# Attention, routed experts and a dense layer on one core: GpSimd issues the first gather before it splits two weight pieces

**Trace summary.** One profiled execution on the slowest core, in us unless ns is written; L12 is line 12 of the kernel. 1 busy time (PEld: TensorE's weight loads), 2 busy tenths in 40 slices (PEclk: granted clock), 3 DMA queues, 4 the chain that ended last, 5 costly groups with the idle time before them and its releaser, 6 DMA issues. The chain is left out here.

```text
span 1033.5 us, 20379 instructions
## 1 busy us (share of the span) xinstructions
PE 960.5 (93%) x5312; PEld 791.9 (77%) x5313; DVE 512.4 (50%) x1183; ACT 435.9 (42%) x1040; POOL 407.4 (39%) x609
## 2 busy tenths in 40 slices
PE   5999999999999338999999999994999999999998
PEld 4676677677677227888888888873999999999996
DVE  4677687778677668834748850000432121212121
ACT  4566677677667603433333333342332221212111
POOL 5576666666667234645546553324010100000000
PEclk8899999899999768999999999996999999999999
DMA  5343634543634248635536651103320100000000
GB/s 135 76 112 80 144 86 108 120 110 84 149 80 132 78 56 248 223 106 162 189 113 209 208 184 41 41 31 104 120 72 21 41 22 12 21 21 11 21 11 31
DMA packets 44241, 98.43 MB, mean 95 GB/s; under 512 B 13992, under 2 KB 17064, under 8 KB 44208
## 3 DMA queue, kind: packets, MB, share of 16 engines
q1 hardware_dynamic: 37168, 80.17, 28.2%
q0 software_dynamic: 3440, 11.27, 3.6%
q10 hardware_dynamic: 3600, 6.56, 1.6%
HBM read 81.90 MB, written 16.08 MB: 95 GB/s over the span
## 5 line engine op out<-in xcount | busy, mean ns | idle before, releaser
L668 PE MATMUL psO<-pT,v_sb 96*64 96x288 f32 (+2 forms) x576 | 129.5, 372 | 0.6 <-ACT pT L570 0.6
L343 POOL TENSOR_SCALAR decay<-cumrow,cumcol 96x96 f32<-96x96 f32 (+2 forms) x192 | 118.9, 619 | 25.0 <-DMA cumrow<-cum_dram 13.4
L540 ACT ACTIVATE prob<-negs,rowmin 96x96 f32<-96x96 f32 (+2 forms) x192 | 109.4, 570 | 38.7 <-DVE rowmin L411 36.9
L1106 POOL TENSOR_TENSOR m_h_low<-hT,m_h_high 128x512 fp32r<-128x512 f32 x50 | 79.2, 1606 | 103.4 <-ACT hT L1154 103.4
L668 PEld LDWEIGHTS psO<-pT,v_sb 96*64 96x64 f32 x576 | 76.6, 142 | 50.3 <-issue 7.9
L411 DVE CUSTOM_DVE_ANT_0 negs<-psS,decay 96x96 f32<-96x96 f32 (+2 forms) x192 | 96.3, 502 | 32.6 <-POOL decay L348 19.4
L651 PE MATMUL psT<-ident,prob 96*96 96x96 f32 x672 | 94.3, 257 | 6.1 <-DVE pT L461 5.4
L762 DVE TENSOR_TENSOR wexp_low<-raw,wexp_high 128x1024 fp32r<-128x1024 f32 x62 | 98.8, 1596 | 2.1
L1456 PE MATMUL o_psU<-x_high,wb_high 128*128 128x384 f32 x288 | 97.5, 339 | 0.0
L1458 PE MATMUL o_psU<-x_high,wb_low 128*128 128x384 f32 x288 | 96.3, 334 | 0.0
L1457 PE MATMUL o_psU<-x_low,wb_high 128*128 128x384 f32 x288 | 96.2, 334 | 0.0
(11 more groups left out here) (166 smaller groups left out, 1969.9 us busy)
## 6 DMA issues: line engine op xcount, KB each, us to landing
raw<-in_w SPq DMA_DIRECT2D x64, 512.0 KB, 4.6
qk_raw<-in_qk SPq DMA_DIRECT2D x64, 288.0 KB, 4.5
cumrow<-cum_dram SPq DMA_DIRECT2D x32, 216.0 KB, 4.1
ys_dram<-y ACTq DMA_DIRECT2D x25, 256.0 KB, 2.0
v_sb<-in_v SPq DMA_DIRECT2D x32, 144.0 KB, 2.1
x_dram<-xall SPq DMA_DIRECT2D x4, 1152.0 KB, 6.8
raw<-in_wf SPq DMA_DIRECT2D x6, 768.0 KB, 4.5
out_rows_dram<-out_rows SPq DMA_DIRECT2D x18, 256.0 KB, 2.0
```

The lines of the kernel that those rows point to most:

```text
L343: nc.gpsimd.tensor_scalar(decay[:, slot, 0:n], cumrow[:, p, 0:n], 1.0, cumcol[:, p, u:u + 1], ALU.mult, ALU.add).then_inc(decay_raw, 1)
L540: nc.scalar.activation(prob[:, u % 3, 0:n], negs[:, u % 3, 0:n], ACT.Exp, bias=rowmin[:, u % 3:u % 3 + 1], scale=-1.0, accum_out=rowsum[:, ...
L668: last = nc.tensor.matmul(psO[0:D, at:CW], v_sb[:, p, j, :], pT[c][:, j, at:CW], start=(j == 0), stop=(j == nj - 1))
L1106: nc.gpsimd.tensor_tensor(hl[:, half, :], hT[:, half, :], hh[:, half, :].bitcast(F32), ALU.subtract).then_inc(h_lo, 1)
```

**Starting point.**

| | before |
|---|---|
| time, median of 3 runs | 1033.94 us (1029.02 to 1035.24) |
| span of the profiled execution | 1033.5 us |
| mean granted TensorE clock | 0.957 |
| busy share PE / VectorE / ScalarE / GpSimd | 93% / 50% / 42% / 39% |
| gather of tile 0 issued by GpSimd | 371.91 us |
| first transpose of the experts' stage on PE | 377.17 us |

**Task.**

```python
# attention: 4 batches x 8 heads, 576 tokens, head size 64
scores = np.where(causal, -1e9, scale * q @ k.T + decay)
attn   = softmax(scores)
x      = (attn @ v).reshape(2304, 512)
# experts: 8 of them, d_ff 1024
logits     = normed(x) @ normed(expert_emb).T / tau
expert_idx = np.argmax(logits, axis=1)
gate_w     = softmax(logits)[np.arange(N), expert_idx]
for e in range(E):
    mask = expert_idx == e
    out[mask] = gate_w[mask, None] * (np.maximum(x[mask] @ w1[e], 0.0) @ w2[e])
# dense layer, d_ff 768
h   = np.maximum(np.maximum(x @ w1, x @ w2), x @ w3)
out = h @ w_out
```

**Modification.** GpSimd's block in routing changes order: the two splits now come after the gather. VectorE waits until these two pieces are split before it splits pieces 2 and 3, so that `pieces_split` still counts the pieces in their order.

```diff
             @block.gpsimd
             def _(pool):
-                for q in range(2):
-                    pool.wait_ge(d.pieces_high, q + 1)
-                    piece_low(nc.gpsimd, d, q, *expert_piece(d, 0, 0, q))
-
                 pool.wait_ge(tile_hot_ready, 1)
...
                 pool.wait_ge(d.now_ready, 1)
                 gather_rows(nc, d)
+
+                for q in range(2):
+                    pool.wait_ge(d.pieces_high, q + 1)
+                    piece_low(nc.gpsimd, d, q, *expert_piece(d, 0, 0, q))
 
             @block.vector
...
+                dve.wait_ge(d.pieces_split, 2)
                 for q in range(2, d.QW):
                     dve.wait_ge(d.pieces_high, q + 1)
                     piece_low(nc.vector, d, q, *expert_piece(d, 0, 0, q))
```

**After the run.** New time over old: 1.0063, so slower.

The changed kernel takes 1039.94 us (median of 4 runs, 1038.79 to 1040.77); the kernel before took 1032.81 us beside it. The ratio is 1.0063, 95% interval 1.0036 to 1.0090: some 7 us slower.

The account below looks back on a forecast made before the run. Routing was taken as a chain of small VectorE operations whose end releases the experts, with TensorE busy from expert 1's first product to the end. Sum: 1033.94 - 0.2 + 3 = about 1037 us, range 1031 to 1044.

Parts of the forecast that it names:

- the two stores: SyncE's stores of positions and gates, forecast to go out together near 374.5 us and overlap for the most part.
- the 4 us won: VectorE's chain in routing: without waiting for GpSimd, some 4 us shorter, gather issued near 368 us instead of 371.9.
- routing then ends near 376.5 us against 376.7: End of routing: GpSimd's moved split and VectorE's 2.29 us behind it take back the 4 us; experts' start hardly shifts.
- 0.2 us sooner: Start of the experts' stage: the small gain from routing's end, entered in the sum as -0.2.
- 4 us at SyncE: SyncE's reload of expert 1's weights: some 4 us later if the stores overlap for the most part.
- 3 us at TensorE: Part of expert 1's 4 us delay reaching TensorE, after 1.0 us of slack: 3 us.
- its rival: Stores one after the other: 10.3 us later at SyncE, about 1046 us; slower by over 1%, chance 0.17.
- SyncE's wait for them: SyncE reloads expert 1's weights only after both stores and two small loads; the path of the 3 us to TensorE.

**Why the prediction was right, and where it was not.**

**The time.** About 1037 us were forecast, within 1031 to 1044, as a small loss; 1039.94 us were measured, 7.1 us above the kernel before, where 3 us had been expected. The sign and its reason, the two stores side by side, were right. That the time fell inside the range is in part luck: the loss was more than twice the one forecast, and half of it came by a wait that the sum had at nothing.

**The main cause** is the store of the positions: 2304 single words, which SyncE may issue only after two weight loads that wait for GpSimd's splits. Moved behind the gather, the splits push it from 9.8 to 20.7 us after the first matmul of routing, beside the equal store of the gates. Together they held the DMA engines until 40.3 us after that matmul (32.9 before), and the second tile's gather and the remaining weight loads came in behind them. With the positions stored ahead of the weight loads and nothing else altered, so that splits and weight loads stayed as late, the kernel took 1035.48 us, 0.17% above the kernel before and not clear of noise. Holding back that one store in the kernel before, without any other part of the change, made it 1.00% slower. With both stores written as 96 runs of 96 bytes in the changed kernel, it took 1030.12 us, 0.40% less than before the change; the output stage then reads the words in the wrong order, so this shows the cost of the stores' form and is no kernel to use.

**What held: the 4 us won.** The prediction said that two small VectorE operations only waited for GpSimd and that the gather would be issued some 4 us sooner. They fell from 2.32 and 2.19 us to 0.35 and 0.17 us, and the gather went out 4.00 us sooner, measured from routing's first matmul. As forecast this was worth nothing by itself: the moved splits took the time back before routing ended, and TensorE's first transpose is released by the end of routing, not by the gather.

**The step that failed: "routing then ends near 376.5 us against 376.7".** The prediction put VectorE's last two pieces straight behind GpSimd's splits. It forgot that VectorE still had the gates' chain to run beside those splits. An addition on 24 elements that takes 0.16 us alone took 5.53 us, until the second split was over, and about 2 us of the gates' chain came after it. The 4.00 us won became 1.38 us lost at the gates' store, and the experts' stage began 1.66 us later instead of 0.2 us sooner. VectorE's last pieces account for 1.37 us of that; the rest fits SyncE, whose issue of the gates' store took 2.37 us instead of 0.32 us and ended at 374.52 us, after VectorE (374.33 us). The wait that the change adds on VectorE cost nothing: the splits ended at 370.04 us, and VectorE reached its pieces at 372.04 us. Letting the splits wait for the gates brought the addition back to 0.16 us and no time: with the positions stored first as well, the kernel took 1035.97 us, since the splits come ahead of VectorE's pieces either way.

The Trainium skill's page "SBUF — State Buffer", section "SBUF: two separate sides", says that VectorE and GpSimd share one pair of ports as an exclusive lock, which a VectorE operation needs in a 2-port mode or with two SBUF inputs, and that whichever starts first keeps it for its whole instruction while the other is fully blocked. The trace agrees that VectorE stood until the splits were over, 5.53 us in place of 0.16 us. It does not agree in the order: VectorE's addition is recorded 0.85 us ahead of the first split, and it waited for two of them.

**The term that was mis-sized: the two stores.** The prediction let them overlap for the most part, with 4 us at SyncE, for which it gave no working, and 3 us at TensorE. Side by side they took 15.9 and 17.9 us, where alone they took 10.3 and 11.9 us: the last landed 7.4 us later, of which 1.4 us is its later issue. That lies between the 4 us and the 10.3 us of its rival, one store after the other at about 1046 us.

**The path that was mistaken.** The prediction carried the stores' delay to TensorE through SyncE's wait for them and so through expert 1's weights alone. The larger part came through the second gather: TensorE waited 6.68 us for it, 3.00 us before; the prediction named this only beside its rival. Expert 1's weights added 2.39 us, and not by SyncE's wait alone: with that wait and the two small loads moved behind all weights, TensorE still waited 2.30 us. VectorE splits in order, and a weight load issued right behind the stores in the same queue landed 19 us after its issue (374.92 to 393.95 us), 9.9 us before the change. That the 2.39 us lie near the 3 us forecast by another path is luck.

**The sum of the 7.2 us, from the two traces:** 1.66 us late start; 0.58 us more for tile 0 up to that wait, with seven matmuls of 0.63 us (granted clock 0.50, the level of 1.2 GHz) instead of five, most of the others at 0.40 us (1.00, 2.4 GHz); 3.68 us more waiting for the second gather; 1.09 us back up to tile 2, 0.96 us of it in the next product, where one matmul took 0.63 us instead of six; 2.39 us waiting for expert 1's weights. That is the 7.22 us read at tile 2's first matmul. How the clock came to rise sooner in the second of these products was not tried.

**What to carry to other kernels.**

When work moves on one engine, follow the semaphores that it raises: the cost here came not from the moved work but from a small store that stood behind it in another engine's list. Here a store's cost lay in its number of pieces, not its bytes: 9 KB in single words held up a gather and 512 KB loads, and what else was in flight when it went out decided the price. The 4 us won on VectorE's chain were worth nothing here, because what was moved stood in the same chain again before the next stage started.

**What the runs showed of the hardware.**

- 9 KB in 2304 words of 4 bytes took 10.3 to 18.9 us to land; in 96 runs of 96 bytes it took 2.2 and 3.1 us. Two stores in single words issued 0.4 to 1.7 us apart took 19.3 to 20.0 us from the first issue to the last landing, not far from the 22.2 us of the two apart. The Trainium skill's page "DMA: Bandwidth & Descriptors", section "Why small descriptors are slow (HBM only)", gives each packet and each operation a fixed overhead beside its bytes; the runs agree in kind, 10.3 us at the least in single words against 3.1 us at the most in runs, for the same bytes; how large that overhead is they do not show.
- A gather of 128 rows issued while such stores were in flight reached TensorE only once the last store was over: 3.7 us after its landing before the change, 2.2 us after it in the changed kernel, 4.6 us with the positions held back alone, 4.0 us with the positions stored first, 4.9 us with the splits behind the gates as well, 0.2 us with the loads of positions and gates moved behind all weights. It is on another queue than the stores. Why it does not get its share of the engines sooner was not tried.
- A VectorE operation on two tensors waited for one GpSimd split each time (2.32 and 2.19 us before the change, 0.35 and 0.17 us without a split beside them). An operation on one tensor waited until GpSimd's splits in a row were over: the addition of a constant took 5.53 us instead of 0.16 us, a conversion 3.80 us instead of 0.69 us. The issue of a gather alone did not hold it up (0.16 us beside one before the change). What decides this order was not tried.
